# Attention stage of a linear-attention and two-layer MoE kernel: f32 products in two 64-column groups of the array

## What was changed

Every f32 matmul of `sum_kv` and `numerator` that used 128 columns of weights becomes two matmuls of 64 columns: one writes PSUM partitions 0 to 63 (the lower column group), the other 64 to 127 (the upper), with the same moving data. The half tiles, which one matmul of 128 weight columns and 162 moving columns did for both heads, become one product per head, in the lower group alone. The two `sum_kv` of a pair stand next to each other, with the last q transpose behind them. `divide` for the second head becomes the same three operations as for the first, and each head's numerator waits for its own head's previous division. Rows of the half tiles that are no longer written are set to 1.0 once.

```diff
--- before.py
+++ after.py
@@ -64,6 +64,7 @@
     PIECES = 4
     UNITS = TOK // (2 * P) + 2 * E
     PC = WCOL // PIECES
+    HALVES = [slice(0, P // 2), slice(P // 2, P)]
     assert FEAT == P and 2 * D == P and TOK % P == 0 and H % 4 == 0 and E % 2 == 0 and 2 * REST == P
 
 
@@ -199,7 +200,6 @@
         ps_tr = [bank(3), bank(4)]
         ps_kv = bank(5, 4 * VW).rearrange("p (g w) -> p g w", g=2)
         ps_num = [bank(6 + hh, RT * KW).rearrange("p (t d) -> p t d", d=KW) for hh in range(2)]
-        ps_both = ps[:, 6 * BANK + FULL * KW:6 * BANK + FULL * KW + 2 * KW]
 
         ps_kvT = bank(4, 2 * P)
         ps_kvg = bank(3, 4 * GW).rearrange("p (g h e) -> p g h e", g=2, e=GW)
@@ -792,20 +792,11 @@
                 if p == 0 and hh == 0 and not (isinstance(b, int) and b == 0):
                     dve.wait_ge(s_xold, b)
                 dve.wait_ge(s_num, i * 2 + (hh + 1))
-                T = (RT, FULL)[hh]
-                num = ps_num[hh][:, 0:T, :]
-                tail = ps_both[REST:P, KW:2 * KW]
-                if hh == 1:
-                    v_.tensor_scalar(den[REST:P, 1, FULL:RT], tail[:, D:D + 1], 1e-6, None, ALU.add)
-                link(v_.tensor_scalar(den[:, hh, 0:T], num[:, :, ZCOL[hh]], 1e-6, None, ALU.add))
+                num = ps_num[hh]
+                link(v_.tensor_scalar(den[:, hh, :], num[:, :, ZCOL[hh]], 1e-6, None, ALU.add))
                 link(v_.reciprocal(den[:, hh, :], den[:, hh, :]))
-                last = v_.tensor_tensor(x_rows[:, 0:T, p, hh * KW:(hh + 1) * KW], num,
-                                        den[:, hh, 0:T].unsqueeze(2).to_broadcast([P, T, KW]), ALU.mult)
-                if hh == 1:
-
-                    last = v_.tensor_tensor(x_rows[0:REST, FULL, p, KW:2 * KW], tail,
-                                            den[REST:P, 1, FULL:RT].to_broadcast([REST, KW]), ALU.mult)
-                last.then_inc(s_x, 1)
+                v_.tensor_tensor(x_rows[:, :, p, hh * KW:(hh + 1) * KW], num,
+                                 den[:, hh, :].unsqueeze(2).to_broadcast([P, RT, KW]), ALU.mult).then_inc(s_x, 1)
 
             def logits_sum(b):
                 dve.wait_ge(s_x, H * (b + 1))
@@ -924,8 +915,9 @@
             guard(1, 0, True)
             lo_part(1, 1, 1)
             guard(0, 0, True)
-            v_.memset(x_new[REST:P, FULL, :, :], 0.0)
-            v_.memset(den[:, 1, :], 1.0)
+            dve.wait_ge(s_shift[0], 1)
+            for num in ps_num:
+                v_.memset(num[REST:P, FULL, :], 1.0)
             pairs(0, True, False)
             dve.wait_ge(s_made, MADE)
             v_.scalar_tensor_tensor(rows_i[:, :], first[:, :], float(2 * P), region[0:1, :], ALU.mult, ALU.add)
@@ -1152,11 +1144,14 @@
                         pe.wait_ge(s_kvsb, i)
                     if b is not None:
                         pe.wait_ge(s_ranksb, b)
-                t_.matmul(ps_kv[:, half, :], k_feat[:, half, PL - 1, :], v_last[:, par, :], start=True, stop=False)
+                for c in HALVES:
+                    t_.matmul(ps_kv[c, half, :], k_feat[:, half, PL - 1, c], v_last[:, par, :], start=True, stop=False)
                 for hh in range(2):
                     for t in range(FULL):
-                        last = t_.matmul(ps_kv[:, half, hh * VW:(hh + 1) * VW], k_feat[:, half, 2 * t + hh, :], vv[:, par, (hh * FULL + t) * VW + hh:(hh * FULL + t + 1) * VW + hh],
-                                         start=False, stop=(hh == 1 and t == FULL - 1))
+                        v_t = vv[:, par, (hh * FULL + t) * VW + hh:(hh * FULL + t + 1) * VW + hh]
+                        for c in HALVES:
+                            last = t_.matmul(ps_kv[c, half, hh * VW:(hh + 1) * VW], k_feat[:, half, 2 * t + hh, c], v_t,
+                                             start=False, stop=(hh == 1 and t == FULL - 1))
                 if half == 1:
                     last.then_inc(s_kv, 1)
 
@@ -1178,16 +1173,17 @@
                 if hh == 0:
                     pe.wait_ge(s_kvgsb, i + 1)
                 if not first:
-                    pe.wait_ge(s_x, i * 2)
-                for t in range(FULL):
+                    pe.wait_ge(s_x, i * 2 + (hh - 1))
+                for t in range(RT):
                     for half in range(2):
-                        last = t_.matmul(ps_num[hh][:, t, :], q_feat[:, half, 2 * t + hh, :],
-                                         kv_rows[:, half, hh * KW:(hh + 1) * KW], start=(half == 0), stop=(half == 1))
-                if hh == 0:
-
-                    for half in range(2):
-                        last = t_.matmul(ps_both, q_feat[:, half, PL - 1, :], kv_rows[:, half, 0:2 * KW],
-                                         start=(half == 0), stop=(half == 1))
+                        kv = kv_rows[:, half, hh * KW:(hh + 1) * KW]
+                        if t == FULL:
+                            last = t_.matmul(ps_num[hh][0:REST, t, :], q_feat[:, half, PL - 1, HALVES[hh]], kv,
+                                             start=(half == 0), stop=(half == 1))
+                            continue
+                        for c in HALVES:
+                            last = t_.matmul(ps_num[hh][c, t, :], q_feat[:, half, 2 * t + hh, c], kv,
+                                             start=(half == 0), stop=(half == 1))
                 last.then_inc(s_num, 1)
 
             def ranks(b):
@@ -1213,8 +1209,8 @@
                     q_transpose(i, 0)
                     q_transpose(i, 1)
                     sum_kv(i, par, loads, 0, very_first, b if not first and p == 2 else None)
+                    sum_kv(i, par, loads, 1, very_first, None)
                     q_transpose(i, 2)
-                    sum_kv(i, par, loads, 1, very_first, None)
                     if more:
                         project(0, i + 1, range(0, 2))
                     kv_transpose(i)
```

## The computation

```python
def phi(x):
    proj = np.einsum('bhsd,df->bhsf', x, w_phi)
    proj = proj - np.max(np.abs(proj), axis=-1, keepdims=True)
    return np.concatenate([np.exp(proj), np.exp(-proj)], axis=-1)
q_p, k_p = (phi(q), phi(k))
kv = np.einsum('bhsf,bhsd->bhfd', k_p, v)
z = np.sum(k_p, axis=2)
num = np.einsum('bhsf,bhfd->bhsd', q_p, kv)
den = np.einsum('bhsf,bhf->bhs', q_p, z)[..., None] + 1e-06
attn_out = num / den
# then x = attn_out as (4608, 512), and two MoE layers of 8 experts, top 1,
# each h = relu(x[mask] @ w1[e]); y = h @ w2[e], scaled by the gate
```

## Where the time went without the edit

| What | Value |
|---|---|
| median of 3 runs | 1468.37 us (1466.02 to 1472.62) |
| profiled execution, its own time | 1476.76 us |
| its span | 1475.1 us |
| TensorE matmuls busy | 1421.9 us (96%) |
| TensorE weight loads busy | 1321.9 us (90%) |
| VectorE busy | 846.8 us (57%) |
| ScalarE busy | 539.2 us (37%) |
| granted TensorE clock, mean | 0.98 |
| chain that ended last | TensorE 91%, VectorE 3%, DMA 2% |
| numerators, L1184 | 1024 matmuls of 81 columns, mean 281 ns, 129.4 us busy |
| value sums, L1158 | 1024 matmuls of 65 columns, mean 272 ns, 121.6 us busy |

### Its profile

One profiled execution on the slowest core, in us unless ns is written; L12 is line 12 of the kernel. 1 busy time (PEld: TensorE's weight loads), 2 busy tenths in 40 slices (PEclk: granted clock), 3 DMA queues, 4 the chain that ended last, 5 costly groups with the idle time before them and its releaser, 6 DMA issues.

```text
span 1475.1 us, 28936 instructions
## 1 busy us (share of the span) xinstructions
PE 1421.9 (96%) x10177; PEld 1321.9 (90%) x10178; DVE 846.8 (57%) x1758; ACT 539.2 (37%) x798; POOL 189.9 (13%) x169
## 2 busy tenths in 40 slices
PE   7999999999996999999999999998999999999996
PEld 7999999999996889999989889987988889989995
DVE  6767787787786445545566646436355355254432
ACT  3445455454553324424244424223133133133210
POOL 1001101101124310010101011013011111110100
PEclk9989999999997999999999999998999999999998
DMA  3354234234324423424323415116144243135111
GB/s 106 103 165 130 77 118 141 84 111 141 88 62 153 131 93 108 143 54 143 125 100 121 143 45 158 29 44 223 43 155 158 92 172 99 57 137 168 57 31 35
DMA packets 128184, 160.14 MB, mean 109 GB/s; under 512 B 54028, under 2 KB 101132, under 8 KB 119952
## 3 DMA queue, kind: packets, MB, share of 16 engines
q1 hardware_dynamic: 116560, 126.11, 27.9%
q0 software_dynamic: 11440, 33.25, 6.0%
q10 hardware_dynamic: 144, 0.28, 0.1%
HBM read 120.95 MB, written 43.70 MB: 112 GB/s over the span
## 4 chain that ended last, share of the span: by engine, by line
PE 91%; DVE 3%; DMA 2%; issue 1%; SPq 1%; POOL 1%; ACT 1%; DVEq 0%; POOLq 0%; ACTq 0%
PE ps L1278 10%; PE ps L1280 9%; PE ps L1279 9%; PE ps L1292 9%; PE ps L1293 9%; PE ps L1294 9%; PE ps L1184 8%; PE ps L1158 7%; PE ps L1130 3%; PE ps L1131 2%; PE ps L1132 2%; PE ps L1256 2%; PE ps L1144 2%; PE ps L1189 1%; PE ps L1249 1%
## 5 line engine op out<-in xcount | busy, mean ns | idle before, releaser
L1278 PE MATMUL ps<-xT_hi,w_hi 128*128 128x256 f32 x1184 | 342.6, 289 | 13.8 <-DVE xT_lo L1011 13.2
L1280 PE MATMUL ps<-xT_lo,w_hi 128*128 128x256 f32 x1184 | 337.4, 285 | 0.0
L1279 PE MATMUL ps<-xT_hi,w_lo 128*128 128x256 f32 x1184 | 337.2, 285 | 0.0
L654 ACT ACTIVATE hT_hi<-ps 128x512 fp32r<-128x512 f32 x148 | 88.4, 598 | 519.3 <-PE ps L1280 519.3
L1023 DVE SCALAR_TENSOR_TENSOR hT_lo<-ps,hT_hi 128x512 fp32r<-128x512 f32 x148 | 102.1, 690 | 274.1 <-ACT hT_hi L654 274.1
L1278 PEld LDWEIGHTS ps<-xT_hi,w_hi 128*128 128x128 f32 x1184 | 229.4, 194 | 18.3 <-issue 11.9
L1292 PE MATMUL ps<-w_hi,hT_hi 128*128 128x512 f32 x592 | 232.4, 393 | 0.0
L1293 PE MATMUL ps<-w_lo,hT_hi 128*128 128x512 f32 x592 | 230.7, 390 | 0.0
L1294 PE MATMUL ps<-w_hi,hT_lo 128*128 128x512 f32 x592 | 230.3, 389 | 0.0
L1279 PEld LDWEIGHTS ps<-xT_hi,w_lo 128*128 128x128 f32 x1184 | 229.4, 194 | 0.9
L1280 PEld LDWEIGHTS ps<-xT_lo,w_hi 128*128 128x128 f32 x1184 | 229.2, 194 | 0.0
(11 more groups left out here) (185 smaller groups left out, 2099.8 us busy)
## 6 DMA issues: line engine op xcount, KB each, us to landing
w_raw<-w SPq DMA_DIRECT2D x64, 1024.0 KB, 6.6
qk<-qk_in SPq DMA_DIRECT2D x64, 320.0 KB, 4.0
xs<-routed SPq DMA_DIRECT2D x156, 128.0 KB, 3.1
vv<-v_in SPq DMA_DIRECT2D x32, 256.0 KB, 3.3
routed<-nobody_row SPq DMA_DIRECT2D x20, 264.0 KB, 3.5
v_last<-v_last_in SPq DMA_DIRECT2D x32, 64.0 KB, 2.8
xs<-routed SPq DMA_DIRECT2D x24, 64.0 KB, 3.3
out<-ys,id_i POOLq DMA_INDIRECT x44
```

The costliest lines, as they stand in the source:

```text
L1278: t_.matmul(o, hi[:, k, cols], xT_hi[:, k, 0:w * P], start=(k == 0), stop=False)
L1279: t_.matmul(o, lo[:, k, cols], xT_hi[:, k, 0:w * P], start=False, stop=False)
L1280: last = t_.matmul(o, hi[:, k, cols], xT_lo[:, k, 0:w * P], start=False, stop=(k == KT - 1))
```

## A guess before measuring

TensorE's f32 weight loads were taken to pace attention, the gain stopping at VectorE's about 11.7 us a pair: 1468 - 71 = 1397 us, fewer operations (10 us) and remaining turn waits about cancelling; range 1370 to 1490 us.

## Measured

Change in run time: -2.3%.

The changed kernel takes 1434.84 us (median, 1434.03 to 1436.67), the kernel before 1468.38 us in the same comparison: 33.5 us less, ratio 0.977 with a 95% interval of 0.9746 to 0.9795. The forecast was 1397 us, in a range of 1370 to 1490 us.

The account below looks back on a forecast made before the run.

Parts of the forecast that it names:

- TensorE paces the kernel before, by weight loads: Attention: TensorE busy 348.25 of 350 us; 72 f32 weight loads, about 115 ns each, take about 8.3 of a pair's 13.93 us.
- Loads and matmuls of the two groups overlap, so that a slot of 115 ns shrinks to 60 to 85 ns: Value sums and numerators in attention: overlapping column groups would leave TensorE needing 10 to 11.7 us a pair of heads.
- the strongest case for a slower kernel: Attention's weight loads run one after the other, each smaller pair some 10% dearer, four drains paid: 1513 us; slower 0.26.
- The change of array shape costs about 0.15 us, hidden: TensorE in attention: switching array shape four times a pair may cost some 0.15 us each, an estimate that stays hidden.
- VectorE's operations become fewer, up to 10 us: VectorE in attention: two small operations fewer could add 10 us to the 71 us gain.
- VectorE's waits for TensorE, 2.2 us a pair of heads, nearly vanish and give 71 us: Attention: VectorE's waits of 10.2 + 26.6 + 18.6 us over 25 pairs nearly go; 2.2 x 32 = 71 us saved.
- Waits at the turns of the projection region take back about 10 us: Attention: waits remaining at turns of the one projection region take back about what fewer VectorE operations add, 10 us.
- The MoE layers stay as they are: MoE layers: the change leaves them as they are.

## Review

### Why the prediction was half right and too low

The direction held, and with it the part of the mechanism that concerns TensorE; the part that concerns VectorE, and with it the size, did not: 71 us were forecast and 33.5 us came. Point by point. In what follows the low part of q or k is what VectorE computes for the projection, by subtracting the high part that ScalarE has rounded.

**TensorE paces the kernel before, by weight loads: right, but only by a small margin.** From 60 to 410 us it was busy 348.25 of 350 us, and 16 loads for matmuls of 65 columns took 1.87 us. Yet with the value sums alone in two column groups, 1.5 us of TensorE time less a pair of heads, a pair became only 0.26 us faster, and TensorE then waited for VectorE's low part. (The pair of 13.93 us from which the forecast started holds rank products that come once a batch; the pair behind it takes 339.75 - 326.06 = 13.69 us.)

**Loads and matmuls of the two groups overlap, so that a slot of 115 ns shrinks to 60 to 85 ns: right.** 32 loads of 64 columns take 1.07 us, 67 ns for two. TensorE's busy time over 31 pairs fell from 426.5 to 362.1 us, to 11.7 us a pair, the upper end of the 10 to 11.7 us that had been forecast for it. That it is the two groups and not only the smaller loads is seen where one group works alone: its loads start 0.07 us apart, those of two groups 0.03 us. The Trainium skill says so too (TensorEngine Tiling (Array Packing), Key Properties: different tiles can load weights and multiply in parallel), and the trace agrees. So the strongest case for a slower kernel, weight loads one after the other at 1513 us, did not occur.

**The change of array shape costs about 0.15 us, hidden: near in size, not shown to be hidden.** The 0.15 us had no row behind it. Ahead of the value sums, where the array goes from 128 to 64 columns, the trace shows 0.17 us without a load, 3.2 us over 19 pairs, and none in the kernel before. The 0.17 us ahead of the numerators stood there already before the change and are no price of it. The same section of the Trainium skill has the rule that a change of tiling mode drains the engine, and the trace agrees at the value sums. No run shows whether this time is hidden.

**VectorE's operations become fewer, up to 10 us: right.** The divisions of a pair of heads took 581 + 496 + 245 + 2 x 190 + 162 + 164 + 157 = 2185 ns and now take 2 x (581 + 190 + 155) = 1852 ns, 0.33 us less, 11 us in 32 pairs.

**VectorE's waits for TensorE, 2.2 us a pair of heads, nearly vanish and give 71 us: wrong, and this is the step that failed.** Three waits had been added up, 10.2 us for the value sums, 18.6 us for the numerators and 26.6 us for the gate product, over 25 pairs. Only the first two wait for what became faster. The third, in the middle of a pair, waits for the end of a chain of handoffs (VectorE copies kv, TensorE transposes it, ScalarE copies it, TensorE multiplies by the gate weights), with parts of the q projection in between, none of which the change makes faster. In a pair before and in one after, the copy of the gate logits starts the same 2.21 us behind the kv copy, with the same wait of 1.05 us in it. By itself this wait was 1.06 x 32 = 34 us of the 71 us. VectorE's idle time over the 31 pairs from the first kv copy to the last (26.4 to 455.9 us before, 23.5 to 415.8 us after), in us:

| VectorE waits ahead of | before | after |
|---|---|---|
| the kv copy (value sums) | 18.6 | 0.9 |
| the first operation behind the numerators | 21.9 | 4.0 |
| the copy of the gate logits | 32.9 | 35.6 |
| the low part (mostly ScalarE's high part) | 0.5 | 10.3 |
| the guards' maximum (projections) | 11.2 | 12.2 |
| all idle time of VectorE | 98.4 | 75.6 |
| VectorE busy | 331.1 | 316.7 |

The three waits of the forecast fell from 73.4 to 40.5 us instead of to nearly nothing, and a new one of 10 us came. In all, 31 pairs became 37.2 us shorter, 22.9 us of it VectorE's idle time and 14.3 us its work. Of the work 10.3 us are the divisions; the rest has not been taken apart.

The experiments agree that the gain does not go by the TensorE time that a part saves, but nearer by the waits of VectorE that it ends. The value sums alone, with 1.5 us of TensorE time less a pair, brought 8 us; the numerators and divisions alone, with 1.1 us less, brought 25 us. Together that is the whole.

**Waits at the turns of the projection region take back about 10 us: wrong in place and size.** The guards' wait for the projections hardly grew, 11.2 to 12.2 us. Something else took time back, which had not been seen: at each turn of a batch ScalarE's copy of the finished rows waits for a scatter to land. Before the change that wait was as long (4.83 us at one turn, 5.54 us at one after) but TensorE had other work meanwhile; now it holds back the q exponentials, and behind them the transposes and the gate product. With this copy put later the kernel took 1424.72 us, 10 us less. The granted clock over the 31 pairs, 0.99 before and 0.97 after the change, was 0.99 again with it, so part of the 10 us may be stretches at the lower of TensorE's two clock levels; what they cost by themselves was not measured.

**The main cause, outright:** the forecast counted as gain a wait of VectorE, 34 of its 71 us, that the change did not shorten (32.9 us over 31 pairs before, 35.6 us after). TensorE's changed blocks became faster by 2.6 us a pair of heads (4.0 to 2.5 us for the value sums, 4.1 to 3.0 us for the numerators), but a pair became faster only by 1.20 us, 13.85 to 12.65 us. VectorE still waits over 1.1 us in the middle of each pair for the unchanged handoffs, and TensorE, idle for 2 of 350 us before, is idle for 30 of 340 us: 12.2 us of these it waits for VectorE's low part, 8.0 us for ScalarE's copy of the transposed kv, 5.2 us for VectorE's kv copy and 3.6 us for ScalarE's q exponentials. The middle wait can't be taken out at its place: with the gate copy moved to ScalarE the time stayed (1435.75 us) and VectorE waited before the guards instead, 33.8 us in 240 us where that wait had been 7.1 us. That VectorE's ordered work, busy 275.45 of 340 us, sets the length of a pair together with these handoffs is how these rows read; no run shows it by itself. The Trainium skill (TensorEngine Tiling (Array Packing), PSUM Bottleneck) warns that tiling speeds up TensorE but not the evacuation of PSUM, and says "After 4× TensorE speedup, PSUM copy may become bottleneck". Here the blocks became 1.4 to 1.6 times as fast, and the trace agrees only in direction: TensorE's share of the chain that ended last fell from 91 to 78% and VectorE's rose from 3 to 8% (VectorE's two copies of a pair out of PSUM take only 0.42 and 0.23 us; its guards and divisions read PSUM too).

**The MoE layers stay as they are: right,** 1019.2 and 1017.0 us from the last kv copy to the end.

What stays open: what holds a pair at 12.3 us once the batch copy is out of the way. An order of the q projection that let TensorE start before VectorE's low part gave 5.3 us more, where 12 to 22 us had been expected of a loop of projections and guards; taking also the gate copy from VectorE and the gate product from ahead of the projection's end gave nothing that can be measured. VectorE was then busy 203.44 of 240 us and its waits were spread over guards and low parts. No run made VectorE's work itself shorter with all else equal.

### What to carry to other kernels

When a faster engine may hand the pace to the next one, don't let all of that one's waits vanish: for each wait ask which instruction ends it, and count only those that end with an instruction that the change makes faster. A wait at the end of a chain of handoffs stays, and here, moved away from one place, it came back at the next. Then look at every in-order engine that was early so far for a wait on something with a fixed duration, such as a scatter: it costs nothing only as long as the others are slow.

### What the runs showed of the hardware

An f32 matmul in two column groups of 64 runs 1.7 to 1.9 times as fast as one of 128 columns. For the same weights the distance of loads (0.14 and 0.19 us are the durations of a single load of 64 and of 128 columns) is, for moving tensors of 65 columns, 2 x (1.07 - 0.14) / 31 = 60 ns against (1.87 - 0.19) / 15 = 112 ns, and for 81 columns 2 x (1.18 - 0.14) / 31 = 67 ns against 111 ns. Where one group works alone, it is 70 ns for each load of 64 columns.

An element-wise operation of VectorE with two SBUF operands stood far longer than usual where GpSimd ran beside it. At the end of attention one of 128x40, which mostly takes 0.20 us, stood for 7.34 us while two GpSimd subtractions of 128x2048 ran, and for 2.84 us at an earlier turn of a batch:

```profile
381.19 4.59 POOL L494 TENSOR_TENSOR w_lo<-w_raw,w_hi 128x2048 fp32r<-128x2048 f32 x1 [14.61 <-ACT w_hi L589]
...
382.99 2.84 DVE L810 TENSOR_TENSOR shifted<-lg,top 128x40 f32<-128x40 f32 x1
...
422.08 8.98 POOL L494 TENSOR_TENSOR w_lo<-w_raw,w_hi 128x2048 fp32r<-128x2048 f32 x2
...
423.78 7.34 DVE L810 TENSOR_TENSOR shifted<-lg,top 128x40 f32<-128x40 f32 x1
```

It is so in the kernel before as well, with 2.49 us. Each time the operation ends within 0.1 us of GpSimd's end (423.78 + 7.34 = 431.12 against 422.08 + 8.98 = 431.06 us). That GpSimd is the cause is read from this overlap alone and was not tried.
